# Moving eight of the attention units of the first block one position forward

**Profiler page.** How to read it: one execution, slowest core, us unless ns; L and a number is a source line. 1 busy time by engine, 2 the same in 40 slices (tenths; PEclk the granted TensorE clock), 3 DMA queues, 4 the chain that set the end, 5 groups by cost and what they waited for, 6 DMA issues and landing times.

```text
span 1004.1 us, 16966 instructions
## 1 busy us (share of the span) xinstructions
PE 993.9 (99%) x5568; PEld 908.0 (90%) x5568; DVE 601.0 (60%) x1181; ACT 485.5 (48%) x1188; POOL 479.0 (48%) x595
## 2 busy tenths in 40 slices
PE   8999999999999999999999999999999999999997
PEld 8888888888888888888888889999999999999997
DVE  7846655445544445445444546668666866686664
ACT  6644444334343433343434436557555755575552
POOL 6633455663665466456515704426532644262222
PEclk9999999999999999999999999999999999999999
DMA  8544334351434253232144568755755575556531
GB/s 192 121 103 111 95 84 114 80 149 63 119 92 122 70 141 107 77 108 83 59 139 149 189 225 264 253 158 160 249 158 158 161 248 159 158 163 199 158 95 51
DMA packets 164366, 140.11 MB, mean 140 GB/s; under 512 B 112433, under 2 KB 133810, under 8 KB 163762
## 3 DMA queue, kind: packets, MB, share of 16 engines
q1 hardware_dynamic: 163026, 138.77, 47.5%
q10 hardware_dynamic: 1248, 0.20, 0.1%
HBM read 105.12 MB, written 33.82 MB: 138 GB/s over the span
## 4 chain that ended last, share of the span: by engine, by line
PE 97%; DVE 1%; issue 1%; POOL 0%; DMA 0%; ACT 0%; DVEq 0%; POOLq 0%
PE ps_v L1600 15%; PE ps_g L1600 15%; PE acc L1636 15%; PE acc L1708 5%; PE acc L1706 5%; PE acc L1707 5%; PE ps_t L1556 4%; PE ps_y L1578 3%; PE ps_x L1684 2%; PE ps_x L1686 2%; PE ps_x L1685 2%; PE ps_y L1686 2%; PE ps_y L1684 2%; PE ps_y L1685 2%; PE ps_y L1574 2%; PE ps_y L1583 1%
## 5 line engine op out<-in xcount | busy, mean ns | idle before, releaser
L780 POOL TENSOR_TENSOR xh<-stage,xh 128x384 fp32r<-128x384 f32 x96 | 98.5, 1048 | 192.5 <-ACT xh L1038 191.3
L1636 PE MATMUL acc<-xh,arena 128*128 128x512 f32 x648 | 165.1, 398 | 0.0
L1600 PE MATMUL ps_v<-xh,arena 128*128 128x512 f32 x648 | 164.4, 398 | 0.0
L1600 PE MATMUL ps_g<-xh,arena 128*128 128x512 f32 x648 | 164.4, 398 | 0.0
L1600 PEld LDWEIGHTS ps_v<-xh,arena 128*128 128x128 f32 x648 | 117.8, 188 | 22.3
L1600 PEld LDWEIGHTS ps_g<-xh,arena 128*128 128x128 f32 x648 | 117.7, 188 | 22.2
L1636 PEld LDWEIGHTS acc<-xh,arena 128*128 128x128 f32 x648 | 117.7, 188 | 22.0
L932 ACT COPY dec<-ps_t 48x128 f32<-48x128 f32 x166 | 43.0, 259 | 164.4 <-PE ps_t L1551 163.3
L974 ACT CAST xh<-hid 128x512 fp32r<-128x512 f32 x72 | 44.6, 620 | 106.7 <-DVE hid L1285 106.7
L1707 PE MATMUL acc<-arena,xh 128*128 128x384 f32 x276 | 92.2, 334 | 0.0
L1708 PE MATMUL acc<-arena,xh 128*128 128x384 f32 x276 | 92.2, 334 | 0.0
(11 more groups left out here) (257 smaller groups left out, 2371.7 us busy)
## 6 DMA issues: line engine op xcount, KB each, us to landing
arena<-w_parts SPq DMA_DIRECT2D x160, 384.0 KB, 3.5
w_parts<-xh SPq DMA_DIRECT2D x24, 512.0 KB, 2.9
raw<-in_r SPq DMA_DIRECT2D x24, 192.0 KB, 3.7
raw<-in_v SPq DMA_DIRECT2D x24, 192.0 KB, 3.9
y<-y_stage SPq DMA_DIRECT2D x6, 768.0 KB, 4.1
dec<-y SPq DMA_DIRECT2D x4, 1152.0 KB, 7.3
w_down<-xh SPq DMA_DIRECT2D x12, 384.0 KB, 2.6
arena<-w_down SPq DMA_DIRECT2D x4, 1152.0 KB, 6.3
```

The lines of the kernel that those rows point to most:

```text
L780: pool.tensor_tensor(h_part(p, u, 1), sig[:, u, :], h_part(p, u, 0).bitcast(f32), ALU.subtract).then_inc(hlo2_done, 1)
L1600: last = pe.matmul(out_ap, lhs, rhs, start=(done == 0), stop=(done == total - 1))
L1636: last = pe.matmul(acc[m][:, 0:tokens(n)], x, z, start=(f == 0 and e == 0), stop=(f == NF - 1 and e == 2), skip_group_check=True)
```

**Starting point.**

| | before |
|---|---|
| median of 3 runs | 1004.84 us (1004.36 to 1005.73) |
| the profiled execution's own time | 1005.67 us |
| its span | 1004.1 us |
| TensorE busy | 993.9 us (99%) |
| VectorE busy | 601.0 us (60%) |
| ScalarE busy | 485.5 us (48%) |
| GpSimd busy | 479.0 us (48%) |
| granted TensorE clock | 0.998 |

**Task.**

```python
for t in range(S):
    cur = np.einsum('bhd,bhe->bhde', u[None] * kt, vt)
    y[:, :, t] = np.einsum('bhd,bhde->bhe', rt, state + cur)
    state = w[None, :, :, None] * state + np.einsum('bhd,bhe->bhde', kt, vt)
...
xn = x / np.sqrt(np.mean(x * x, axis=-1, keepdims=True) + 1e-06) * rms_g
g = xn @ w_gate                                 # 384 -> 1536
x = (g * (1.0 / (1.0 + np.exp(-g))) * (xn @ w_val)) @ w_out
...
gate = 1.0 / (1.0 + np.exp(-(x @ w_gate)))      # second layer
out = (gate * (x @ w_val)) @ w_out
```

**Change tried.**

```diff
@@ -268,7 +268,7 @@
             first = LEAD if j == 0 else FIRST[j + 1] // P * PAIRS
             last = FIRST[j + 2] // P * PAIRS
             for n, a in enumerate(range(first, last)):
-                begins[2 + n * 28 // (last - first) if j == 0 else 3 * NF * j - 4 + n * 32 // (last - first)] = a
+                begins[1 + n * 29 // (last - first) if j == 0 else 3 * NF * j - 4 + n * 32 // (last - first)] = a
```

**After the run.** The edit cost 0.52% of the run time.

| | before | after |
|---|---|---|
| median | 1004.72 us (1004.36 to 1005.73, 6 runs) | 1009.94 us (1008.11 to 1011.87, 6 runs) |
| ratio after to before | | 1.0052, 95% interval 1.0039 to 1.0065 |
| the profiled execution's own time | 1005.67 us | 1009.46 us |
| its span | 1004.1 us | 1007.9 us |
| TensorE busy | 993.9 us | 995.9 us |

The account below looks back on a forecast made before the run. The prediction took TensorE to set the time: 1004.84 us, plus 2.9 for a new wait at unit 28, minus 0.3 won at unit 20, gave 1007.4 us, with a range of 1006.2 to 1008.2.

Parts of the forecast that it names:

- That TensorE sets the time: Whole kernel: after the start TensorE hardly waits, so every wait of it adds to the end; moved matmuls alone change nothing.
- Unit 20, forecast as 0.3 us won: At unit 20, a value product between turn and scores was to win 0.3 us of TensorE's 0.90 us wait.
- The new wait, forecast as 2.9 us: Before unit 28's outputs, TensorE was to wait about 2.9 us for the mask, held behind chunk 6's normalisation on VectorE.
- the sum held the wait alone: Forecast total: 1004.84 us plus 2.9 for the new wait minus 0.3 at unit 20, giving 1007.4 us.
- The way to the other side: At chunk 6's normalisation: GpSimd reaches the factor one position sooner, no new wait arises, time 1004.5 us; no separate chance given.

**Why the prediction was wrong in size and right in direction.**

The prediction was 1007.4 us, a loss of 2.6 us; the kernel took 1009.94 us, a loss of 5.2 us, beyond the range of 1006.2 to 1008.2.

**The main cause.** The change lets the outputs of unit 27, the last of chunk 6, come at position 19 instead of 20. VectorE's normalisation of that chunk then stands at position 20, ahead of the hidden product and of the mask of unit 28. It needs a factor that GpSimd makes only after it has split weight slice 8, so VectorE stood still for 6.28 us (2.74 before), and TensorE waited 2.75 us for the mask. With the factor put ahead of the split and every unit left where the change has it, the kernel took 1004.60 us; with unit 27 alone put back, 1004.75 us, against 1005.17 us for the kernel before, measured anew beside them. With units 26 and 27 alone moved it took 1009.39 us.

**That TensorE sets the time.** Right: it had no wait at the outputs of unit 28 before, and between the two traces its last matmul moved from 998.82 to 1002.78 us. Of these 3.96 us, 2.23 are the later start of those outputs and 1.7 the slower clock behind them; no later stage took the delay up.

**Unit 20, forecast as 0.3 us won.** A value product now lies between its turn and its scores, but its outputs follow the scores directly. Right in size as far as the trace shows: the wait of 0.90 us ahead of the scores became one of 0.52 us ahead of the outputs. The 0.38 us are below what the times can tell: with unit 27 put back and the seven others moved, the ratio to the kernel before was 0.9997 with an interval of 0.9987 to 1.0007.

**The new wait, forecast as 2.9 us.** Right: TensorE was to wait for the mask of unit 28, held up behind the normalisation and the hidden product. The factor was forecast for the same time as before, 99.5 us, and was done at 98.8, with all of TensorE's timeline 0.66 us earlier. Normalisation, hidden product and mask followed each other at 98.86, 99.39 and 99.99, ended at 100.40, and TensorE went on at 100.46. Against the kernel with the factor ahead of the split, where the same outputs start at 97.57, that is 2.9 us (2.75 of them shown as idle). The rule at work is that VectorE takes its instructions in order. The Trainium skill, page "TensorE: Matmul & The Clock Gate", section "Architectural detail: the array is 16× 32×32, not 1× 128×128", calls the queues of ScalarE and VectorE strict FIFO. The trace agrees: the value product that the hidden product reads had its last matmuls under way at 92.9 us, and the hidden product started at 99.39, behind the normalisation.

**The step that failed: the sum held the wait alone.** It put the matmuls behind the wait at no extra time, as if they would take as long as before. In the profiled execution they ran at half clock instead. The granted clock was 0.50 from 102 to 104 us and 0.64 and 0.65 in the microseconds beside them. The nine matmuls of the value product took 3.66 us; before they took 2.33. From the outputs of unit 28 to the next down product there were 5.19 us, against 3.49 us in the kernel with the factor ahead of the split. So the fall of the clock cost 1.7 us in the profiled execution. With the wait filled by 12 matmuls that nobody reads the delay was the same and the clock stayed at 1.00 behind it; the kernel took 1007.39 us, a loss of 2.3 us (1.4 to 3.3), which agrees with the 2.6 us of the prediction. The missing term is the difference, 2.9 us of the 5.2, and both losses have intervals of about 1 us to each side. Of the 2.9 us the traces show 1.7: the last matmul ended at 1002.78 us in the changed kernel and at 1001.14 with the wait filled. Whether longer falls in executions without a trace make up the other 1.2 us, or the noise does, is open.

**Why the times spread.** The six executions went from 1008.11 us at a mean clock of 0.999 over 1009.46 to 1010.28 us at 0.997 to 1010.84 and 1011.87 us at 0.996. One thousandth of the clock over the span is 1.0 us, so the times go with the mean clock. But the mean is no clean measure of the fall: it takes in the low clock behind the last matmul, which costs nothing and which alone brought the profiled execution of before to 0.998. Means of 0.997 and 0.996 came up only in the two kernels in which TensorE stood through this wait. In one of them, with only units 26 and 27 moved, the profiled execution had the same wait (2.76 us) and no fall of the clock, and took 1008.18 us, against 1005.17 us for the kernel before. So the wait alone costs about 3 us. What the fall adds was traced once, 1.7 us; that the spread of 3.8 us is a fall of between nothing and nearly 4 us is argued from the times, and no trace of a longer fall was taken. It is in favour that the spread was 1.3 us with the wait filled. The Trainium skill, the same page, section "What's actually happening", says that the array's clock has two states, 1.2 GHz when it has been idle and 2.4 GHz when busy. The trace agrees as to the levels, 0.50 and 1.00; 0.64 and 0.65 are microseconds in which it changed.

**The way to the other side**, that the factor would come a position sooner as well, did not happen: it stood behind the split on GpSimd. The exchange of the two steps on GpSimd made it so, and that kernel took 1004.60 us, beside 1004.5 us named for this case.

**What to carry to other kernels.**

Before an operation is moved forward in a list that one engine works through in order, look at what it waits for and at what then stands behind it: here a wait that had cost nothing held up TensorE by 2.9 us once the mask stood behind it. If the producer is itself behind unrelated work, move the producer first; here one exchange of two lines on GpSimd took away the whole loss. And to a new wait of TensorE add the slower matmuls that may follow it: here the kernel with a new wait of 2.75 us took 5.2 us longer, and 2.3 us longer with the wait filled.

**What was not expected of the hardware.**

A wait of 2.75 us in the midst of steady work was enough for the granted clock to fall to half, and the fall came after the wait: TensorE was working again at 100.46 us, the microsecond from 101 shows 0.64, and it was at full clock again from 105. A wait of the same length (2.76 us), in the kernel with only units 26 and 27 moved, brought no fall, and neither did the waits of 0.90 us before and 0.52 us after at unit 20. Behind the last matmul it differs as well: before, it ended at 998.82 us and the clock was 1.00 up to 1001 and 0.53 in the next microsecond; with the factor ahead of the split it ended at 997.97 us and the clock was 1.00 to the end of the span at 1003.1. Matmuls that nobody reads, run through the wait, kept the clock at 1.00 and won back 2.9 us by the ratios to the kernel before (1.0052 and 1.0023). GpSimd's split of slice 8 took 3.39 us with the factor put ahead of it, where VectorE made the mask and the lower half of the hidden tile beside it (95.7 to 97.0), and 2.94 us in the changed kernel, where VectorE stood still. The mask alone isn't it: before, it ran beside the split (96.35 to 96.77), which took 2.95 us. Whether the lower half of the hidden tile lengthens the split was not tried.
